# Low halves of the feed-forward weights, subtracted on GpSimd instead of VectorE

## The edit

All 32 subtractions move from VectorE to GpSimd, which already issued the loads of `stage`. GpSimd's two loops over the loads become one straight sequence: wait for the high half, subtract, wait for its own signal, load chunk k + 2. The counts of `split_lo` no longer start at 2. VectorE's copy of the work and its waits on `split_hi` are gone.

```diff
--- before.py
+++ after.py
@@ -475,17 +475,28 @@
 
 
             pool.wait_ge(kw_ready, 1)
-            with pool.Fori(0, FF // CH) as part:
-                for c in range(DC):
-                    pool.wait_ge(split_lo, part * DC + c + 1)
-                    pool.dma_start(stage[:, c % 2, :], w_in[c * P:(c + 1) * P, ds(part * CH, CH)])\
-                        .then_inc(st_in[c % 2], 16)
-            w_out_pairs = w_out.rearrange("(f i p) n -> p i f n", i=2, p=P)
-            with pool.Fori(0, FC // 2) as f:
-                for i in range(2):
-                    pool.wait_ge(split_lo, f * 2 + (NCH + i + 1))
-                    pool.dma_start(stage[:, i, :].rearrange("p (a n) -> p a n", a=1),
-                                   w_out_pairs[:, i, ds(f, 1), :]).then_inc(st_in[i], 16)
+            def load_stage(k):
+
+                if k < NCH:
+                    part, c = divmod(k, DC)
+                    src = w_in[c * P:(c + 1) * P, part * CH:(part + 1) * CH]
+                else:
+                    src = w_out[(k - NCH) * P:(k - NCH + 1) * P, :]
+                pool.dma_start(stage[:, k % 2, :], src).then_inc(st_in[k % 2], 16)
+
+            load_stage(0)
+            load_stage(1)
+            for k in range(NCH + FC):
+                pool.wait_ge(split_hi, k + 1)
+                if k < NCH:
+                    at = slice(k * CH, (k + 1) * CH)
+                    lo, hi = win_lo[:, at], win_hi[:, at]
+                else:
+                    lo, hi = wout_lo[:, k - NCH, :], wout_hi[:, k - NCH, :]
+                pool.tensor_tensor(lo, stage[:, k % 2, :], hi.bitcast(F32), ALU.subtract).then_inc(split_lo, 1)
+                if k + 2 < NCH + FC:
+                    pool.wait_ge(split_lo, k + 1)
+                    load_stage(k + 2)
 
 
             pool.wait_ge(scattered, GT * DMA_START)
@@ -684,7 +695,7 @@
                     if f == 0:
                         pe.wait_ge(x_ready, g * DC + DC)
                     if f * P % CH == 0:
-                        pe.wait_ge(split_lo, (f * P // CH + 1) * DC + 2)
+                        pe.wait_ge(split_lo, (f * P // CH + 1) * DC)
                     if f >= 2:
                         pe.wait_ge(g_full, g * FC + f - 1)
                     for c in range(DC):
@@ -695,7 +706,7 @@
                     ins.then_inc(l1_done, 1)
 
                 def down(f):
-                    pe.wait_ge(split_lo, NCH + f + 1 + 2)
+                    pe.wait_ge(split_lo, NCH + f + 1)
                     pe.wait_ge(g_ready, g * FC + f + 1)
                     if f == 0:
                         pe.wait_ge(row_act, 2 * g + START)
@@ -998,7 +1009,6 @@
 
             for count, steps in ((rt, RT), (rt_exp, 2), (tb, 3)):
                 dve.sem_inc(count, steps)
-            dve.sem_inc(split_lo, 2)
             dve.memset(qT[:, :, :, :], 0.0)
             dve.memset(kW[:, :, :, KEYS + NB:COLS], 0.0)
             dve.memset(kW[:, :, 0, 0:LEAD], 0.0)
@@ -1073,11 +1083,6 @@
                         turn_q(i // PAIRS + 1)
                     if 0 <= i - 1 < NP:
                         norm(i - 1)
-                    if i > SPLIT_FROM and (i - 1 - SPLIT_FROM) % SPLIT_EVERY == 0:
-                        k = (i - 1 - SPLIT_FROM) // SPLIT_EVERY
-                        at = ds(b * (W_ELEMS // B) + k * CH, CH)
-                        dve.wait_ge(split_hi, b * (NCH // B) + k + 1)
-                        low(win_lo[:, at], stage[:, k % 2, :], win_hi[:, at], split_lo)
                     if i - 1 in SPLIT_X:
                         with dve.If(b > 0):
                             split_x(0, SPLIT_X[i - 1])
@@ -1194,9 +1199,6 @@
                     dve.wait_ge(h_exp, g * FC + f + 1)
                     dve.scalar_tensor_tensor(out=gfull[:, f % 2, :], in0=hexp[:, f % 2, :], scalar=-1.0,
                                              in1=HB[f % 2][:, :], op0=ALU.add, op1=ALU.max).then_inc(g_full, 1)
-                    with dve.If(g < 1):
-                        dve.wait_ge(split_hi, NCH + f + 1)
-                        low(wout_lo[:, f, :], stage[:, f % 2, :], wout_hi[:, f, :], split_lo)
                     dve.wait_ge(l2_done, g * FC + max(f - 1, 0) + START)
                     dve.wait_ge(g_high, g * FC + f + 1)
                     low(g_lo[:, f % 2, :], gfull[:, f % 2, :], g_hi[:, f % 2, :], g_ready)
```

## What the kernel has to compute

```python
def _moe_ref(x, w_in, w_out):
    h = x @ w_in
    g = np.where(h > 0.0, h, 1.0 * (np.exp(np.minimum(h, 0.0)) - 1.0))
    return (g @ w_out).astype(np.float32)
```

## Where the time went without the edit

| | us |
|---|---|
| median time of three runs | 683.1 |
| span of the profiled execution | 682.5 |
| TensorE busy (matmuls) | 610.9 (90%) |
| VectorE busy | 307.5 (45%) |
| ScalarE busy | 285.9 (42%) |
| GpSimd busy | 77.5 (11%) |
| chain of waits: TensorE's share | 76% |
| VectorE's share of the chain | 6% |
| one matmul of x_hi and win_hi, 128x512, mean | 0.389 |
| `stage` from `w_in`, issue to landing | 3.8 |
| `stage` from `w_out`, issue to landing | 2.9 |

### Profiler output for the unedited kernel

How to read it: one execution, slowest core, us unless ns; L and a number is a source line. 1 busy time by engine, 2 the same in 40 slices (tenths; PEclk the granted TensorE clock), 3 DMA queues, 4 the chain that set the end, 5 groups by cost and what they waited for, 6 DMA issues and landing times.

```text
span 682.5 us, 11232 instructions
## 1 busy us (share of the span) xinstructions
PE 610.9 (90%) x3093; PEld 489.0 (72%) x3094; DVE 307.5 (45%) x749; ACT 285.9 (42%) x605; POOL 77.5 (11%) x120
## 2 busy tenths in 40 slices
PE   5699985998999999999999999933899999999983
PEld 3377754776888878888878888732688887788872
DVE  6378862996333342233242333462922216962210
ACT  3456652776344454333353333510813226852220
POOL 8000000001000100002000001021012112112000
PEclk8899986999999999999999999955899999999998
DMA  9279015222111100002000023034941104921000
GB/s 219 70 160 256 33 38 109 69 63 56 54 47 47 47 15 0 0 0 62 0 0 0 0 62 123 1 62 147 403 164 48 47 31 164 332 94 36 31 15 20
DMA packets 58248, 53.29 MB, mean 78 GB/s; under 512 B 43133, under 2 KB 45213, under 8 KB 58222
## 3 DMA queue, kind: packets, MB, share of 16 engines
q1 hardware_dynamic: 52526, 37.42, 19.5%
q0 software_dynamic: 5696, 15.57, 7.7%
HBM read 46.62 MB, written 7.14 MB: 79 GB/s over the span
## 4 chain that ended last, share of the span: by engine, by line
PE 76%; SPq 7%; DVE 6%; ACT 3%; issue 3%; DMA 3%; DVEq 0%; ACTq 0%; POOL 0%; POOLq 0%
PE bank L540 70%; SPq L322 5%; PE bank L747 2%; PE bank L604 2%; DMA estage<-in_moe_w 1%; SPq L292 1%; DMA vtail<-in_v 1%; PE bank L728 1%; ACT wexp L817 1%; DVE nmax L1050 1%; PE bank L657 1%; DVE g_lo L1012 1%; DVE gfull L1195 1%; DVE probn L1064 1%; ACT hexp L919 1%
## 5 line engine op out<-in xcount | busy, mean ns | idle before, releaser
L1195 DVE SCALAR_TENSOR_TENSOR gfull<-hexp,bank 128x512 f32<-128x512 f32 x48 | 33.0, 687 | 149.3 <-ACT hexp L919 147.2
L917 ACT ACTIVATE hexp<-bank 128x512 f32<-128x512 f32 x48 | 28.7, 598 | 131.2 <-PE bank L540 131.1
L540 PE MATMUL bank<-wout_hi,g_hi 128*128 128x512 f32 x192 | 76.3, 398 | 5.0 <-DVE g_lo L1012 5.0
L540 PE MATMUL bank<-wexp,xs_hi 128*128 (+1 forms) x240 | 78.1, 407 | 2.6 <-DVE xs_lo L1012 1.4
L540 PE MATMUL bank<-wout_hi,g_lo 128*128 128x512 f32 x192 | 74.8, 390 | 0.0
L540 PE MATMUL bank<-wout_lo,g_hi 128*128 128x512 f32 x192 | 74.8, 390 | 0.0
L540 PE MATMUL bank<-x_hi,win_hi 128*128 128x512 f32 x192 | 74.8, 389 | 0.0
L540 PE MATMUL bank<-x_hi,win_lo 128*128 128x512 f32 x192 | 74.7, 389 | 0.0
L540 PE MATMUL bank<-x_lo,win_hi 128*128 128x512 f32 x192 | 74.7, 389 | 0.0
L843 ACT ACTIVATE prob<-bank,nmax 128x192 f32<-128x192 f32 x96 | 39.5, 417 | 54.9 <-DVE nmax L1050 54.8
L540 PE MATMUL bank<-wexp,hs_hi 128*128 x240 | 59.5, 400 | 1.8 <-ACT hs_hi L817 1.8
(11 more groups left out here) (187 smaller groups left out, 1014.8 us busy)
## 6 DMA issues: line engine op xcount, KB each, us to landing
estage<-in_moe_w SPq DMA_DIRECT2D x40, 512.0 KB, 6.9
stage<-in_moe_w_in POOLq DMA_DIRECT2D x16, 256.0 KB, 3.8
stage<-in_moe_w_out POOLq DMA_DIRECT2D x16, 256.0 KB, 2.9
x_rows<-xrow SPq DMA_DIRECT2D x3, 1026.0 KB
kst<-in_k SPq DMA_DIRECT2D x12, 256.0 KB, 5.1
qst<-in_q SPq DMA_DIRECT2D x12, 256.0 KB, 4.4
vst<-in_v SPq DMA_DIRECT2D x4, 768.0 KB, 6.1
vmain<-in_v SPq DMA_DIRECT2D x10, 256.0 KB, 3.1
```

Source lines behind the costliest of these rows:

```text
L540: return pe.matmul(o, l, r, start=start, stop=stop, skip_group_check=True)
L917: act.activation(hexp[:, f % 2, :], HB[f % 2][:, :], ACT.Relu, scale=-1.0).then_inc(h_neg, 1)
L1195: dve.scalar_tensor_tensor(out=gfull[:, f % 2, :], in0=hexp[:, f % 2, :], scalar=-1.0, in1=HB[f % 2][:, :], op0=ALU.add, op1=ALU.max).then ...
```

## On the chip

The edit cost 0.85% of the run time.

The changed kernel took 687.3 us (median of five runs, 687.0 to 690.75) where the kernel before took 683.1 us beside it (median of five, 681.55 to 683.87). The ratio is 1.0085, with a 95% interval of 1.0065 to 1.0106: it is slower by 0.85%. By the medians alone it is 0.61% (4.2 us), as they leave out that two of the five runs took 690.18 and 690.75 us. The prediction was 681.6 us, and a range up to 684.3.

A forecast was written before the change was run, and what follows sets the result against it. The prediction took TensorE to bound attention's first half and the feed-forward part, and VectorE to be on the chain of waits in attention's second half; 683.1 - 1.5 = 681.6 us, range 679.2 to 684.3.

The forecast's parts named there:

- TensorE bounds the first batch of attention and the feed-forward blocks, so work taken from VectorE there brings nothing: TensorE is busy for all of 40 to 60 and 180 to 240 us; subtractions leaving there shorten nothing that ends last.
- The low halves of w_in lie on the chain in the second batch, and up to 1.56 us come back: Attention's second half: waits run through VectorE, low halves with 0.68 and 0.60 us; TensorE's idle time bounds the gain.
- the 1.5 us forecast: Gain counted in attention's second half, out of TensorE's 1.56 us idle time in 120 to 160 us.
- GpSimd needs 0.6 to 1.2 us for a subtraction: Estimate for 512 columns with two inputs, from a 1.02 us one-input select over 960; done well before ScalarE wants the stage.
- GpSimd and VectorE don't get in each other's way: Unpriced in the sum: contention at SBUF between the two engines appeared only as the way to a slower kernel.
- The sum behind 681.6 us: Whole kernel: 683.1 us less 1.5 us regained in attention's second half, with the written-out loop costing nothing.
- the strongest way to the other side: Contention at SBUF: 14 subtractions in attention's steady loop hold VectorE 0.8 us each, half on the chain; near 685 us; 0.16.

## Looking back

### Why the prediction was wrong

The main cause: GpSimd's subtraction holds operations of VectorE that read and write SBUF alone. These are `psum_e`, which adds a constant to two row sums, and `probn`, the normalisation; in attention they stand between the maxima and the normalised probabilities that TensorE waits for. The longest `psum_e` went from 0.17 to 0.91 us. Nearly all of the loss, 3.7 to 4.0 us, arose in attention; by the split of the chain 1.0 us of it is a longer load between the batches, whose cause stays open (below). The rest is the holding: six held `psum_e` lie on the chain of waits and make 3.6 to 4.1 us of it, against which stands what the subtractions on VectorE no longer cost. With each GpSimd instruction cut in four, attention lost 2.0 us instead of 4.0. With only the w_in subtractions on GpSimd the kernel kept the full loss (ratio 1.0084); with only the w_out ones there was none (1.0009). With the exponentials read from PSUM instead, in both kernels, the same change took the time from 689.34 to 687.66 us instead of from 683.1 to 687.3, and attention ended 0.4 us earlier by it instead of 4.0 us later.

- *TensorE bounds the first batch of attention and the feed-forward blocks, so work taken from VectorE there brings nothing.* Right for the feed-forward blocks: their 16 subtractions moved alone made 1.0009. For the first batch it holds for work that leaves, but not for work that comes. It lost 2.15 us, the most of the three parts of attention.
- *The low halves of w_in lie on the chain in the second batch, and up to 1.56 us come back.* They did lie there and are gone. The size was drawn from TensorE's idle time in a fixed window, which was no guide here: its busy time from 120 to 160 us rose by 0.75 us, and yet the second batch became 1.1 us longer. With the exponentials in PSUM, where `psum_e` and `probn` aren't held, the change brought 1.7 us between the medians, but the intervals overlap, and in the profiled executions attention ended only 0.4 us earlier. So the 1.5 us forecast are neither shown nor refuted.
- *GpSimd needs 0.6 to 1.2 us for a subtraction.* It took 1.28 us, just outside. The length as such did no harm to the loads: before its 16 subtractions of w_in GpSimd sat idle for 115.7 us in all, waiting for ScalarE's high half.
- *GpSimd and VectorE don't get in each other's way.* This is the step that failed. The sum behind 681.6 us put the holding at nothing. It was named as the strongest way to the other side, with a chance of 0.16: 0.8 us for each of 14 subtractions, half of them on the chain, near 685 us. The terms of that way came out close: `psum_e` was held for up to 0.75 us, and six holds lay on the chain, with 3.6 to 4.1 us. Its total was too small. It comes out near 685 us (684.5) only if each of the seven holds is set against the 0.6 us that VectorE gives back, 7 x 0.2 = 1.4 us; 7 x 0.8 = 5.6 us less the 1.5 us that the sum takes back would have been 687.2 us. Attention lost 4.0 us net. The place explains why the hold costs more than VectorE gives back. VectorE's own subtraction stood behind `probn`, after TensorE had been served; a hold falls on whatever VectorE does when ScalarE has finished the high half, and in that order this is `psum_e`, right ahead of `probn`.
- What could have been read beforehand: in the kernel before, `probn` took 248, 280 and 321 ns for 64, 128 and 192 elements, 0.57 ns for each further one. The experiment gave the other rate: from PSUM the same three took 275, 342 and 418 ns, 1.1 ns for each. `probn` at the faster of these rates is one of the operations that GpSimd's subtraction held, and at the slower it wasn't. The Trainium skill, in "SBUF — State Buffer", section "Who interferes with whom", says that VectorE in its two-port mode and GpSimd contend for a shared pair of ports, and that the one that issues second fully blocks until the other's instruction is done. The traces agree: `psum_e` ended 0.04 us after GpSimd's subtraction, and cutting that in four brought the longest `psum_e` from 0.91 to 0.46 us. The same section lets an instruction of VectorE with two SBUF inputs contend with a GpSimd instruction that reads SBUF. That agrees with the two operations of VectorE on g in the feed-forward blocks: `g_lo`, with two inputs in SBUF, went from at most 0.69 to 0.90 us, while `gfull`, with one input in PSUM, stayed at 0.69 us throughout.

One part stays open. The load between the two batches took 1.0 us longer (18.7 against 17.7 us), and its issue on the queue was 0.7 to 1.1 us longer in three kernels that subtract w_in on GpSimd whole, with 15.7 to 16.0 us, against 14.9 to 15.0 us in three that don't. In four pieces it was 15.0 us. The longer load is there with the exponentials in PSUM too (18.8 against 17.7 us), where the change cost attention nothing as a whole. How much of the 4.0 us it makes can't be told from this split, as its parts differ by up to 1.1 us between kernels with the same work in attention. Whether the longer issue hangs on when GpSimd issues its last load beside it wasn't tried.

### What to carry to other kernels

Before moving elementwise work from VectorE to GpSimd, list VectorE's operations that will run beside it: those from SBUF to SBUF at the fast rate, however small, and those with two SBUF inputs, can be held until the GpSimd instruction under way is done (here for up to 0.75 of its 1.27 us). Price the move by where those stand in the order and not by VectorE's busy time: 0.7 us taken off behind a hand-over to TensorE is worth less than 0.7 us put ahead of it. With VectorE's operands in PSUM the same move cost nothing here, but putting them there cost more than it saved (689.34 us against 684.18). Four GpSimd instructions instead of one cut the loss in attention from 4.0 to 2.0 us, and no lower total is shown for them.

### What the hardware showed that was not expected

- An operation on two elements is held as a large one: `psum_e` (128x2) took up to 0.91 us instead of 0.16. The reciprocal on the same two elements, also from SBUF to SBUF, ran at 0.17 us in the middle of a GpSimd subtraction, in the kernel with the exponentials in PSUM.
- The hold goes both ways. GpSimd's subtraction of 512 columns had a median of 1.27 us and a longest of 1.54 us on w_in. That one began at 149.12 us, while VectorE's subtraction for `x_lo`, with two inputs in SBUF, ran from 148.84 to 149.53 us; with the exponentials in PSUM the one that began 0.02 us after an `x_lo` took 1.79 us.
- On GpSimd the two-input subtraction took 0.453 us for 128 columns and 1.267 us for 512 (medians), so 2.1 ns for each further column, where the one-input select on bf16 took 1.06 ns for each, its fixed part included (1.02 us for 960).
